# Expert stage of a transformer layer: weights split once per expert on VectorE, slot work on ScalarE and GpSimd, products of two slots interleaved on TensorE

### What does this kernel compute?

```python
def _moe2_ref(x, w_gate, w_output_gate, w1, w2):
    logits = x @ w_gate
    e_idx = np.argmax(logits, axis=1)
    ...
    gate_w = probs[np.arange(N), e_idx]
    eom = 1.0 / (1.0 + np.exp(-(x @ w_output_gate)))
    for e in range(E):
        mask = e_idx == e
        ...
        h = np.maximum(x[mask] @ w1[e], 0.0)
        ye = h @ w2[e]
        out[mask] = gate_w[mask, None] * eom[mask, e, None] * ye

def reference(...):
    x = attention, then _moe_ref (the gated MLP)
    return _moe2_ref(x=x, **moe2_kwargs)
```

### What does the change do?

Each expert's weights are now split once, in pieces of 128x1024, into high and low buffers that hold two experts (chosen by the parity of the expert's number); only one set of raw weights is kept, and each piece of the next expert is loaded as soon as its place has been split. VectorE does all splits except the high parts of the first expert, which ScalarE makes. ScalarE copies the turned tokens and hidden values to memory and makes their high parts; GpSimd makes their low parts and the token weights. TensorE does, for each slot, the turning of the previous slot's hidden values, the first product of this slot, the turning of the next tokens, and then the second product of the previous slot. It reads the number of the slot's expert into a register for each slot and addresses the weights by it. The gathered tokens and the result have two buffers each. The loops are unrolled, and every expert now gets one slot at least.

```diff
--- before.py
+++ after.py
...
+        wL = sb("wL", [P, 2, PIECES, 1024], F32R)
...
+        xg = [sb(f"xg{i}", [P, ROW]) for i in range(2)]
+        xT = sb("xT", [P, KD, P])
         xH, xL = (sb(n, [P, KD, P], F32R) for n in ("cxH", "cxL"))
         h_sb = [sb(f"h_sb{c}", [P, 512]) for c in range(HC)]
+        hT = [sb(f"hT{c}", [P, 4, P]) for c in range(HC)]
...
-            for i in range(2):
-                sp.sem_inc(w_loaded[i], 1)
-            sp.wait_ge(gathered, 16)
-            load_expert(1)
-            sp.wait_ge(tables, 2)
-            for e in range(2, NE):
-
-                end = sp.value_load(ends_i[0:1, e - 2:e - 1], min_val=0, max_val=SLOTS)
-                sp.wait_ge(tile_done, end + 1)
-                load_expert(e)
+            for e in range(1, NE):
+                for i, (piece, source) in enumerate(expert_pieces(sh, w1, w2, e)):
+                    sp.wait_ge(w_ready, PIECES * (e - 1) + i + 1)
+                    sp.dma_start(piece, source).then_inc(raw_loaded[i], 16)
...
+            pool.memset(lim[:, 0:1], -1.0).then_inc(cc, 1)
+            pool.wait_ge(cc, 2)
...
             def gather(j):
-
-                when_apart(pool, gathered, 16 * j, pool_passed)
-                pool.tensor_copy(ids_in[:, :], ids_of(j)).then_inc(ids_in_set, 1)
-                pool.wait_ge(ids_in_set, j + 1)
-                when(pool, x_turned, j)
-                when_apart(pool, exp_done, 2 * j, pool_passed)
-                pool.indirect_dma_start(xg[:, :], None, y_dram[:, :],
-                                        bass.IndirectOffsetOnAxis(ids_in[:, :], 0)).then_inc(gathered, 16)
+                if j >= 2:
+                    pool.wait_ge(x_turned, j - 1)
+                    pool.wait_ge(exp_done, 2 * (j - 1))
+                pool.indirect_dma_start(xg[j % 2][:, :], None, y_dram[:, :],
+                                        bass.IndirectOffsetOnAxis(ids_all[:, j:j + 1], 0)
+                                        ).then_inc(gathered[j % 2], 16)
...
-            def low_parts(j, half, slot):
-
-                for i in POOL_LOW:
-                    when_apart(pool, w_high_act, count(j, half, ACT_HIGH, i), pool_passed)
-                    pool.tensor_tensor(wL[:, half, i, :], raw(slot, half, i), wH[:, half, i, :].bitcast(F32),
-                                       ALU.subtract).then_inc(w_low_pool, 1)
-
-            def body(j, gathers, scatters):
-                e, slot = expert_slot(pool, j)
-                low_parts(j, 0, slot)
...
+            def low_x(j):
+                pool.wait_ge(x_high, j + 1)
+                pool.tensor_tensor(xL[:, :, :], xT[:, :, :], xH[:, :, :].bitcast(F32), ALU.subtract
+                                   ).then_inc(x_ready, 1)
+
+            def low_h(j, c):
+                pool.wait_ge(h_high, HC * j + c + 1)
...
+                pool.tensor_tensor(hL[:, part, :], hT[c][:, :, :], hH[:, part, :].bitcast(F32), ALU.subtract
+                                   ).then_inc(hT_ready, 1)
+
+            def token_weight(j):
+                pool.wait_ge(exp_done, 2 * (j + 1))
...
+                pool.tensor_tensor(wtok[:, j:j + 1], wden[:, j:j + 1], minus_one[:, :], ALU.pow
+                                   ).then_inc(wtok_ready, 1)
...
+            for j in range(SLOTS + 1):
+                if j + 2 < SLOTS:
+                    gather(j + 2)
+                if j >= 1:
+                    for c in range(HC):
+                        low_h(j - 1, c)
+                if j >= 2:
+                    scatter(j - 2)
+                if j + 1 < SLOTS:
+                    low_x(j + 1)
+                    token_weight(j + 1)
             scatter(SLOTS - 1)
...
-            def second_product(j, k):
-                chunk_ready(j, 1, k)
-                if k % 4 == 0:
-                    pe.sem_inc(pe_passed, 1)
-                    pe.wait_ge(hT_ready, HC * j + k // 4 + 1)
-                split_product(1, k, py[:, :], hH[:, k, :], hL[:, k, :], k == 0, k == KF - 1)
-
-            def body(j, more_tiles):
-
-                when_apart(pe, h_ready, HC * j, pe_passed)
+            def weight(w, par, i, c):
+                return w[:, bass.ds(par, 1), i, c * 512:(c + 1) * 512].rearrange("p o n -> p (o n)")
+
+            def first_product(j, e, par):
                 pe.wait_ge(x_ready, j + 1)
-                pe.sem_inc(pe_passed, 1)
+                if j >= 1:
+                    pe.wait_ge(h_ready, HC * j)
                 for k in range(KD):
-                    first_product(j, 0, k)
-                for k in range(KD):
-                    if k == KD // 2:
-                        turn_h(j, 0)
-                    first_product(j, 1, k)
-                if more_tiles:
+                    pe.wait_ge(w_ready, e * PIECES + (k + 1))
+                    begin, end = k == 0, k == KD - 1
+                    for c in range(HC):
+                        pe.matmul(ph[c][:, :], xH[:, k, :], weight(wH, par, k, c), start=begin, stop=False)
+                        pe.matmul(ph[c][:, :], xH[:, k, :], weight(wL, par, k, c), start=False, stop=False)
+                        mm = pe.matmul(ph[c][:, :], xL[:, k, :], weight(wH, par, k, c), start=False, stop=end)
+                mm.then_inc(first_done, 1)
+
+            def second_product(j, e, par):
+                if j >= 1:
+                    pe.wait_ge(y_ready, j)
+                for i in range(KD, PIECES):
+                    pe.wait_ge(w_ready, e * PIECES + (i + 1))
+                    for c in range(2):
+                        k = 2 * (i - KD) + c
+                        if k % 4 == 0:
+                            pe.wait_ge(hT_ready, HC * j + k // 4 + 1)
+                        begin, end = k == 0, k == KF - 1
+                        pe.matmul(py[:, :], hH[:, k, :], weight(wH, par, i, c), start=begin, stop=False)
+                        pe.matmul(py[:, :], hH[:, k, :], weight(wL, par, i, c), start=False, stop=False)
+                        mm = pe.matmul(py[:, :], hL[:, k, :], weight(wH, par, i, c), start=False, stop=end)
+                mm.then_inc(second_done, 1)
+
+            turn_x(0)
+            earlier = None
+            for j in range(SLOTS):
+                current = slot_expert(pe, j)
+                if j >= 1:
+                    for c in range(HC):
+                        turn_h(j - 1, c)
+                first_product(j, *current)
+                if j + 1 < SLOTS:
                     turn_x(j + 1)
-                when_apart(pe, y_ready, j, pe_passed)
-                second_product(j, 0)
-                turn_h(j, 1)
-                for k in range(1, KF):
-                    second_product(j, k)
-                pe.sem_inc(tile_done, 1)
-
-            turn_x(0)
-            body(0, True)
-            with pe.Fori(1, SLOTS - 1) as j:
-                body(j, True)
-            body(SLOTS - 1, False)
+                if j >= 1:
+                    second_product(j - 1, *earlier)
+                earlier = current
+            for c in range(HC):
+                turn_h(SLOTS - 1, c)
+            second_product(SLOTS - 1, *earlier)
...
             def high_x(j):
                 act.wait_ge(x_turned, j + 1)
-                when(act, chunk_used, 2 * KF * (j - 1) + KF)
+                if j >= 1:
+                    act.wait_ge(x_ready, j)
+                    act.wait_ge(first_done, j)
+                act.activation(xT[:, :, :], ptx[:, :], ACT.Copy)
                 act.activation(xH[:, :, :], ptx[:, :], ACT.Copy).then_inc(x_high, 1)
...
             def high_h(j, c):
                 act.wait_ge(h_turned, HC * j + c + 1)
-                when(act, chunk_used, 2 * KF * (j - 1) + 2 * KF)
+                if j >= 1:
+                    act.wait_ge(hT_ready, HC * (j - 1) + c + 1)
+                    act.wait_ge(second_done, j)
+                act.activation(hT[c][:, :, :], pth[c][:, :], ACT.Copy)
                 act.activation(hH[:, 4 * c:4 * c + 4, :], pth[c][:, :], ACT.Copy).then_inc(h_high, 1)
...
+            for i in range(KD):
+                act.activation(wH[:, 0, i, :], w_raw[:, i, :], ACT.Copy).then_inc(w_high_act, 1)
+            high_x(0)
+            router(0)
+            for i in range(KD, PIECES):
+                act.activation(wH[:, 0, i, :], w_raw[:, i, :], ACT.Copy).then_inc(w_high_act, 1)
+            for j in range(SLOTS + 1):
+                if j >= 1:
+                    for c in range(HC):
+                        high_h(j - 1, c)
+                if j < SLOTS:
+                    for c in range(HC):
+                        relu(j, c)
+                if j + 1 < SLOTS:
+                    high_x(j + 1)
+                    router(j + 1)
+                if j >= 1:
                     scale_out(j - 1)
...
-            def low_x(j):
-                dve.wait_ge(x_high, j + 1)
-                dve.tensor_tensor(xL[:, :, :], ptx[:, :].rearrange("p (k c) -> p k c", c=P), xH[:, :, :].bitcast(F32),
```

(222 more changed lines are left out.)

40 lines of the change are left out of this document (6 added, 34 removed).

### Where does the old version spend its time?

One profiled execution on the slowest core, in us unless ns is written; L12 is line 12 of the kernel. 1 busy time (PEld: TensorE's weight loads), 2 busy tenths in 40 slices (PEclk: granted clock), 3 DMA queues, 4 the chain that ended last, 5 costly groups with the idle time before them and its releaser, 6 DMA issues. The chain is left out here.

```text
span 1394.5 us, 21917 instructions
## 1 busy us (share of the span) xinstructions
PE 1160.1 (83%) x6132; PEld 946.9 (68%) x6132; DVE 855.1 (61%) x1614; ACT 548.9 (39%) x1096; POOL 577.0 (41%) x595
## 2 busy tenths in 40 slices
PE   2988888898799999999999999287777766777775
PEld 2877777777588888888888887165555555565554
DVE  2678777776423333333333332478888889888885
ACT  2556655563312111121111111255455545555453
POOL 5688887883100000010001000265565556655563
PEclk9999999998899999999999999599999999999998
DMA  6878898772300000000000003220302604401300
GB/s 132 200 202 206 219 234 222 198 196 69 118 16 16 16 16 31 15 15 15 31 15 15 15 16 121 96 82 31 136 31 77 206 23 151 149 23 49 118 20 1
DMA packets 66939, 123.43 MB, mean 89 GB/s; under 512 B 9946, under 2 KB 21506, under 8 KB 66886
## 3 DMA queue, kind: packets, MB, share of 16 engines
q1 hardware_dynamic: 62278, 111.27, 28.2%
q0 software_dynamic: 4608, 11.51, 2.8%
HBM read 70.60 MB, written 16.23 MB: 62 GB/s over the span
## 5 line engine op out<-in xcount | busy, mean ns | idle before, releaser
L1455 DVE TENSOR_TENSOR wL<-w_sb,wH 128x512 fp32r<-128x512 f32 x250 | 278.3, 1144 | 29.0 <-ACT wH L1336 25.6
L1225 POOL TENSOR_TENSOR wL<-w_sb,wH 128x512 fp32r<-128x512 f32 x150 | 210.1, 1426 | 36.5 <-ACT wH L1336 36.0
L740 POOL DMA_INDIRECT idlist<-ids,pos x18 | 18.9, 1048 | 448.7 <-DVE pos L980 448.7
L925 DVE TENSOR_TENSOR gs<-pg,sig 128x512 f32<-128x512 f32 x54 | 37.3, 691 | 243.7 <-ACT sig L863 243.7
L1336 ACT ACTIVATE wH<-w_sb 128x512 fp32r x300 | 166.4, 619 | 36.3 <-issue 20.8
L1275 PE MATMUL ph<-wH,cxH 128*128 128x512 f32 x200 | 85.7, 429 | 74.5 <-DVE wL L1455 69.9
L1275 PE MATMUL pyc<-wH,hH 128*128 128x512 f32 x200 | 92.1, 460 | 55.9 <-DVE hL L1471 55.9
L863 ACT ACTIVATE sig<-pg 128x512 f32<-128x512 f32 x54 | 32.3, 598 | 248.1 <-PE pv L777 248.1
L367 PE MATMUL heads_out<-v_hl,pTH 128*128 128x208 f32 x480 | 129.3, 300 | 0.0
L369 PE MATMUL heads_out<-v_hl,pTL 128*128 128x208 f32 x480 | 123.0, 288 | 0.0
L1275 PEld LDWEIGHTS ph<-wH,cxH 128*128 128x128 f32 x200 | 38.0, 190 | 102.2 <-DVE wL L1455 89.9
(11 more groups left out here) (187 smaller groups left out, 3049.3 us busy)
## 6 DMA issues: line engine op xcount, KB each, us to landing
w_sb<-w SPq DMA_DIRECT2D x64, 512.0 KB, 4.1
kH_st<-kH SPq DMA_DIRECT2D x64, 144.0 KB, 2.7
kL_st<-kL SPq DMA_DIRECT2D x64, 144.0 KB, 3.1
gv_raw<-gv_chunks SPq DMA_DIRECT2D x12, 512.0 KB, 5.6
v_raw<-v_pairs SPq DMA_DIRECT2D x16, 320.0 KB, 4.1
y_mid<-yr SPq DMA_DIRECT2D x18, 264.0 KB, 2.1
q_raw<-q_pairs SPq DMA_DIRECT2D x16, 288.0 KB, 3.7
k_raw<-k_pairs SPq DMA_DIRECT2D x16, 288.0 KB, 5.1
```

Source lines behind the costliest of these rows:

```text
L1225: pool.tensor_tensor(wL[:, half, i, :], raw(slot, half, i), wH[:, half, i, :].bitcast(F32), ALU.subtract).then_inc(w_low_pool, 1)
L1455: dve.tensor_tensor(wL[:, half, i, :], raw(slot, half, i), wH[:, half, i, :].bitcast(F32), ALU.subtract).then_inc(w_low_dve, 1)
```

### How fast was the old version?

| what | value |
|---|---|
| time, median of 3 | 1393.14 us (1392.11 to 1397.37) |
| profiled execution: time, span | 1396.2 us, 1394.5 us |
| mean granted TensorE clock | 0.949 of full speed |
| busy share of the span: TensorE, VectorE, ScalarE, GpSimd | 83%, 61%, 39%, 41% |
| 1100 to 1200 us (expert stage): TensorE, VectorE, ScalarE, GpSimd busy | 70.94, 88.08, 53.06, 59.39 us |
| the same stretch: granted clock | 0.97 |

### What did the forecast say?

The prediction took TensorE to bind the changed kernel: from 897 us, 25 slots of 12.4 us (310 us), 14 us at the end, 15 us for register reads and 10 us for single-slot experts gave 1246 us, range 1215 to 1285.

### Did it help?

The edit saved 11.6% of the run time.

The kernel takes 1231.3 us (median of 4, 1229.02 to 1232.82) against 1392.62 us (median of 4) before: a ratio of 0.884, 95% interval 0.8821 to 0.8859. The profiled execution took 1231.23 us with a span of 1229.3 us, and its mean granted TensorE clock is 0.965 (0.949 before). TensorE is busy 90% of the span, VectorE 46%, ScalarE 35%, GpSimd 42%.

The account below looks back on a forecast made before the run.

Parts of the forecast that it names:

- That VectorE's splitting set the pace, and that TensorE would after the change: In the 25 slots: VectorE's weight splitting bound the old 19.2 us slot; TensorE would bind at 12.4 us.
- 12.4 us a slot, from 48 matmuls 0.23 us apart and 12 turns: TensorE's work in each slot: 11.0 us of matmuls plus 1.4 us of turns; 25 slots take 310 us.
- the case in which the kernel would have ended slower: TensorE's register-addressed weights make matmuls issue 0.43 us apart: slot 22 us, kernel about 1460 us; chance of slower 0.04.
- 0.6 us a slot for reading the expert's number on TensorE, 15 us in all: Added cost in each slot: reading the expert's number into a register may stop TensorE, 0.6 us each, 15 us total.
- The sign that the prediction leaned on: In VectorE's old loop, two subtractions stretched over 4.23 us, nearly 3 us not work, taken as register-read cost.
- 10 us because experts with one slot leave too little time to split the next: Added cost at single-slot experts: VectorE has too little time to split the next expert's weights, about 10 us in all.
- the 2.1 to 3.1 us forecast: VectorE's cast and subtraction of one double-width weight piece: 2.1 to 3.1 us, 17 to 25 us an expert.
- The tail: After the slots: the last slot's chain, lone second product, scaling and scatter add about 14 us.
- The two costs that never came: Added to the slots and their end: 15 us for register reads on TensorE and about 10 us for single-slot experts.

### Why was the prediction right, and which of its terms were off?

The main cause of the measured 161 us is that the slot lost two limits at once and TensorE's own work became its length: 19.2 us a slot fell to 12.6 on average. Before, TensorE waited 69.9 us for low parts of weights and 55.9 us for low parts of hidden values. In the trace after, a slot takes 12.3 us in the steady part, TensorE is busy for 100.00 of 100 us there, and neither wait is left but for 2.4 us at the end. TensorE's granted clock from 925 to 1150 us rose from 0.94 to 1.00.

- **That VectorE's splitting set the pace, and that TensorE would after the change: right, but half of the reason.** The prediction named the splitting alone as the limit of before and spoke of the order only as what hides the chains. With the split made once per expert but both products of a slot one after the other, the kernel took 1350.5 us, and a slot 17.4 us. With the products interleaved but VectorE loaded with three times its new splitting it took 1345.6 us, and a slot 17.2 us. Each change alone gives less than 50 of the 161 us. Either limit alone adds about 5 us to a slot of 12.3, and both together added 6.9, so lifting one shows the other. Writing out the loops of the kernel before gave nothing: 1395.2 us, ratio 1.0019 (0.9995 to 1.0043). The runs of 1350.5 and 1345.6 us both kept the rest of the change: low parts of tokens and hidden values on GpSimd, weights loaded piece by piece, two buffers for tokens and result. What these give by themselves was not run.
- **12.4 us a slot, from 48 matmuls 0.23 us apart and 12 turns: right.** Turns of hidden values in neighbouring slots start 12.28 us apart. Register-addressed weights do not slow the matmuls, so the case in which the kernel would have ended slower did not come.
- **0.6 us a slot for reading the expert's number on TensorE, 15 us in all: wrong, it is 0.** With four reads a slot the kernel took 1231.8 us against 1231.3. The sign that the prediction leaned on, two subtractions of VectorE that took 4.23 us at a slot's start, was misread. GpSimd ran two subtractions of its own, 2.53 us, inside that stretch, as its row of the kernel before shows (below). In the kernel before with its loops written out, one subtraction of VectorE took 4.22 us while GpSimd ran three in a row for 3.76 us. How much of the original pause was the loop's is not separated.

```profile
1099.63 2.53 POOL L1225 TENSOR_TENSOR wL<-w_sb,wH 128x512 fp32r<-128x512 f32 x2
```

- **10 us because experts with one slot leave too little time to split the next: wrong, it is 0.** After the change TensorE never waits for a low part of weights, while VectorE is idle for 148.7 us because it waits for products to finish. A piece costs it 0.88 + 1.48 us on average, inside the 2.1 to 3.1 us forecast.
- **Missing: the start.** In slot 1 the subtraction that makes the low part of the tokens took GpSimd 9.16 us, because VectorE ran the casts and subtractions of expert 1 without a gap, and TensorE stood for 9.8 us. The matmuls behind that wait started 0.43 us apart for 5 us, in place of 0.23. With VectorE held until that subtraction was done it took 1.26 us, and the kernel 1222.9 us.
- **The tail: 14 us forecast, 19.0 us measured** from the last turns of hidden values at 1210.3 us to the end at 1229.3 us: TensorE waits 2.4 us for the low part, its first matmuls after the wait run at the lower clock, and the last scatter is issued only at 1222.6 us.

The sum was 897 + 310 + 14 + 25 = 1246 us. The trace has 890.8 + 319.5 + 19.0 = 1229.3 us, where 319.5 us run from the first token turn to the last turns of hidden values. The two costs that never came (25 us) weigh more than what was missed in the slots (9.5 us: 12.5 us for the start, less 3 us since a slot took 12.28 us and not 12.4) and in the tail (5 us), and the stage began 6 us earlier, which no run ties to the change. That the total came within 15 us is partly luck: errors of 25 us one way and 14.5 us the other cancel in part.

### What carries over to other kernels?

Where two engines' limits and a chain stand near each other, price each change by the limit that it leaves behind: here either one alone gave less than 50 us of 161. An odd gap in one engine's row should be laid beside the other engines' rows, for VectorE those of GpSimd above all, before it is given to registers or loops. If VectorE has a long unbroken row of splits with slack, and GpSimd has one short operation on the path, let VectorE start after it: here that gave 8.4 us.

### What did the runs show of the hardware?

VectorE and GpSimd can hold each other off for far longer than one instruction. A GpSimd subtraction of two operands in memory took 9.16 us instead of 1.26 while VectorE ran its casts and subtractions in an unbroken row, and it ended 1.1 us after VectorE's last. The other way, a VectorE subtraction that takes 0.68 us alone took 4.22 us beside three of GpSimd's. The Trainium skill, SBUF — State Buffer, section "Who interferes with whom", says that a VectorE instruction with two SBUF inputs, or in a two-port mode, contends with a GpSimd one that reads SBUF, and that whoever issues first has the shared ports for the whole instruction while the other fully blocks. The traces agree that one blocks. The hold did not end with one instruction, though: nine of VectorE's, from 904.92 to 913.09 us, went by before GpSimd's was done. Which of the two is passed over changes. At 1043 us of the same kernel a VectorE subtraction, 1.22 us elsewhere, took 4.10 us beside two of GpSimd's, and the median token subtraction of GpSimd took 1.29 us. What decides it, these runs do not show.

A wait also costs TensorE after its end. With the products of a slot in a row, TensorE stood for 3.14 us, and the next matmuls started 0.43 us apart, the lower of its two clock levels (1.2 GHz), before they were back at 0.23 us (2.4 GHz). After the wait of 1.92 us in the run with VectorE's splits held back they started 0.23 us apart at once. The granted clock from 925 to 1150 us was 0.89 in that kernel and 1.00 in the changed one, where TensorE had no gap. Of the 5.1 us that a slot was longer there (17.4 against 12.3), the waits are 3.3 us (75.0 and 6.7 us over 25 slots); most of the rest is this slower stretch, by the spacing of the matmuls.
